# Attention scores by pairs of heads: tiles of 128 queries of one head on 64 rows of TensorE, with another loading of w_out and another order of calls

**Trace summary.** How to read it: one execution, slowest core, us unless ns; L and a number is a source line. 1 busy time by engine, 2 the same in 40 slices (tenths; PEclk the granted TensorE clock), 3 DMA queues, 4 the chain that set the end, 5 groups by cost and what they waited for, 6 DMA issues and landing times.

```text
span 715.9 us, 11263 instructions
## 1 busy us (share of the span) xinstructions
PE 701.8 (98%) x4278; PEld 645.9 (90%) x4278; DVE 416.2 (58%) x811; ACT 279.5 (39%) x657; POOL 232.1 (32%) x255
## 2 busy tenths in 40 slices
PE   6999999899999999999999999999999999999998
PEld 6788888799998999999989989899899898998986
DVE  5888878887755212277664665346664266661532
ACT  4667657776633222255522324112433034240210
POOL 1566495865740000055440333102422004340000
PEclk8999999999999999999999999999999999999999
DMA  6542432322001000011210023100122001111002
GB/s 172 156 114 80 119 90 68 107 57 57 20 1 60 1 1 0 1 60 60 60 60 1 0 74 103 59 0 0 59 88 88 0 0 59 60 57 44 15 0 73
DMA packets 44340, 37.99 MB, mean 53 GB/s; under 512 B 32912, under 2 KB 33936, under 8 KB 44304
## 3 DMA queue, kind: packets, MB, share of 16 engines
q1 hardware_dynamic: 42672, 36.18, 17.1%
q10 hardware_dynamic: 1632, 1.34, 0.6%
HBM read 35.15 MB, written 2.36 MB: 52 GB/s over the span
## 4 chain that ended last, share of the span: by engine, by line
PE 94%; DVE 2%; DMA 1%; ACT 1%; ACTq 0%; POOL 0%; SPq 0%; issue 0%
PE ps L1603 27%; PE ps L1564 25%; PE ps L1529 9%; PE ps L1544 7%; PE ps L1344 6%; PE ps L1352 4%; PE ps L1401 4%; PE ps L1448 4%; PE ps L1424 3%; PE ps L1294 1%; PE ps L1437 1%; DMA stage<-in_moe_w_out_dram 1%; PE ps L1332 1%; DVE ht_lo L975 1%; PE ps L1404 0%; ACT acc L727 0%
## 5 line engine op out<-in xcount | busy, mean ns | idle before, releaser
L1603 PE MATMUL ps<-ht_lo,ht_hi 128*128 128x512 f32 x288 | 112.2, 390 | 0.0
L1603 PE MATMUL ps<-ht_hi,ht_lo 128*128 128x512 f32 x288 | 112.2, 390 | 0.0
L1603 PE MATMUL ps<-ht_hi 128*128 128x512 f32 x288 | 112.0, 389 | 0.0
L680 POOL TENSOR_TENSOR wb_hi_too<-stage 128x512 f32<-128x512 f32 x8 | 10.4, 1298 | 245.2 <-PE ps L1564 124.9
L727 ACT ACTIVATE ht_lo_too<-ps 128x256 f32<-128x256 f32 (+1 forms) x32 | 13.1, 410 | 135.2 <-PE ps L1564 135.2
L1250 DVE SCALAR_TENSOR_TENSOR acc<-ps,dpe,acc 128x512 f32<-128x512 f32 x27 | 20.2, 750 | 76.3 <-PE ps L1603 76.3
L1603 PEld LDWEIGHTS ps<-ht_hi 128*128 128x128 f32 x288 | 54.1, 188 | 11.3
L1603 PEld LDWEIGHTS ps<-ht_hi,ht_lo 128*128 128x128 f32 x288 | 54.1, 188 | 10.9
L1603 PEld LDWEIGHTS ps<-ht_lo,ht_hi 128*128 128x128 f32 x288 | 54.1, 188 | 10.6
L727 ACT ACTIVATE ht_hi<-ps 128x384 fp32r<-128x384 f32 (+5 forms) x128 | 55.1, 454 | 21.5 <-PE ps L1424 18.0
L1220 DVE SCALAR_TENSOR_TENSOR ht_lo<-ht_lo_too,ht_hi 128x256 fp32r<-128x256 f32 (+1 forms) x96 | 53.2, 581 | 17.5 <-ACT ht_hi L944 16.3
(11 more groups left out here) (223 smaller groups left out, 1921.7 us busy)
## 6 DMA issues: line engine op xcount, KB each, us to landing
stage<-in_moe_w_dram SPq DMA_DIRECT2D x47, 512.0 KB, 3.7
q_sb<-in_q_dram SPq DMA_DIRECT2D x16, 128.0 KB, 2.4
v_sb<-in_v_dram SPq DMA_DIRECT2D x16, 128.0 KB, 2.7
out_dram<-acc SPq DMA_DIRECT2D x8, 256.0 KB, 2.0
k_sb<-in_k_dram SPq DMA_DIRECT2D x14, 128.0 KB, 2.3
stage<-in_moe_w_out_dram SPq DMA_DIRECT2D x3, 512.0 KB, 4.2
stage<-in_moe_w_dram ACTq DMA_DIRECT2D x1, 512.0 KB, 6.1
z_sb<-in_z_prev_dram SPq DMA_DIRECT2D x8, 64.0 KB, 3.4
```

Source lines behind the costliest of these rows:

```text
L1603: i_ = pe.matmul(ps[:, 4 + m % 4, :], ht[x][:, at:at + P], x2b[y][:, ff * 512:(ff + 1) * 512], start=i == 0 and (x, y) == PASSES[0], stop= ...
```

**Timings so far.**

- median of 3 runs: 719.4 us (718.53 to 719.68)
- the profiled execution: its own time, its span: 717.84 us, 715.9 us
- granted TensorE clock, mean: 0.995 of full speed
- TensorE busy: 701.8 us, 98%
- VectorE, ScalarE, GpSimd busy: 416.2 us (58%), 279.5 us (39%), 232.1 us (32%)
- chain that ended last, TensorE's share: 94%; score passes (L1401) 4% of the span

**Reference program.**

```python
scores = scale * np.matmul(q, k.transpose(0, 1, 3, 2))
scores = np.where(causal, -1e9, scores)
a = np.exp(scores - scores.max(-1, keepdims=True)); a /= a.sum(-1, keepdims=True) + 1e-09
local = np.matmul(a, v)
q_p = phi(q)                                  # where(x > 0, x, exp(x) - 1) + 1
mem_out = einsum(q_p, M_prev) / (einsum(q_p, z_prev)[..., None] + 1e-06)
x = g * mem_out + (1 - g) * local             # (1152, 512) after regrouping heads
x = ((x @ w1) * (x @ w2) @ w3) @ w_out
p = domain_probs / domain_probs.sum(-1)
out = sum(p[:, e:e+1] * (np.maximum(x @ moe2_w1[e], 0) @ moe2_w2[e]) for e in range(4))
```

**Change tried.**

- Tiles 0 to 7 become 128 queries of one head: tile i has head i % 2 and the queries of block i // 2. The two heads' tiles of one block form a group; their passes alternate, one on rows 0 to 63 of TensorE, one on rows 64 to 127, into two PSUM banks. q transposed is no longer block-diagonal for these tiles. Tile 8 (the last 64 queries of both heads) stays as it was, through rows of the load.
- A tile's maxima, exponential and normalization cover 128 (i // 2 + 1) columns in place of 64 (i + 1), and the mask covers 128 columns in place of 64.
- The four chunks of w_out are loaded at the start, side by side, into the memory of w1's parts, in place of one after the other through the two stage buffers; GpSimd makes the low part of chunks 1 and 3, VectorE that of 0 and 2.
- The last three `b_piece` results go to three PSUM banks of their own.
- All engines' lists of calls are in a new order.

```diff
-        return (0, 512, 1024, 0, 512, 1024, 0, 1024, SPLIT)[i]
+        return (0, 512, 1024, 0, 512, 1024, 512, 0, 512 + SPLIT)[i]
...
+    GROUPS = ((0, 1), (2, 3), (4, 5), (6, 7), (8,))
+    def tile_width(i):
+        return P * (i // 2 + 1) if i < NT - 1 else S
...
+        wo_raw = [w32[c % 2][:, c // 2 * 1024:(c // 2 + 1) * 1024] for c in range(4)]
...
             def load_w_out(c):
-                if c == 1:
-                    sp.wait_ge(w3_done, 2)
-                else:
-                    sp.wait_ge(wb_lo, c - 1)
-                load_stage(1 - c % 2, wo_v[c])
+                sp.wait_ge(ld_stage[0], 16)
+                sp.dma_start(wo_pair(c), wo_v[c]).then_inc(ld_wo[c], 16)
...
-            act.dma_start(stage_pair(1), wo_v[0]).then_inc(ld_stage[1], 16)
+            for c in range(3):
+                act.dma_start(wo_pair(c), wo_v[c]).then_inc(ld_wo[c], 16)
...
-            def q_part(n, a):
+            def q_part(n):
                 act.wait_ge(qT_done, n + 1)
-                if n == 0 and a == 0:
-                    act.wait_ge(q_zeroed, 1)
-                r = slice(a * D, (a + 1) * D)
-                copy(qT[0][r, :, a, :], tokens(q_bank(n), r).rearrange("p (i r) -> p i r", r=D), SCALE)\
-                    .then_inc(q_hi, 1)
+                copy(qT[0], blocks_of(q_bank(n)), SCALE).then_inc(q_hi, 1)
...
-            for x in range(2):
-                for a in range(2):
-                    i = dve.memset(f(qT[x][a * D:(a + 1) * D, :, 1 - a, :]), 0.0)
-            i.then_inc(q_zeroed, 1)
...
             def b_piece(u, c):
                 if u == 0 and c == 0:
-                    pe.wait_ge(wb_lo, 8)
+                    pe.wait_ge(wb_lo, 4)
                     pe.wait_ge(a0_copied, AHEAD)
+                elif c == 0 and b_bank(u) == W_BANK:
+                    pe.wait_ge(ab0_made, u)
                 elif c == 0:
-                    pe.wait_ge(ab0_made, u)
-                m = piece(wb, u, c)
+                    pe.wait_ge(exp_done, tiles(STEPS - 1))
+                m = piece(wb, u, c, b_bank(u))
...
-            def scores(n, i):
+            def scores(n, g):
...
-                freed = {3: 0, 4: 1, 5: 2, 6: 3, 7: 5, 8: 6}.get(i)
-                if freed is not None:
-                    pe.wait_ge(exp_done, tiles(n, freed))
-                at, w = score_place(i), (i + 1) * D
-                pieces = ((0, w),) if w <= 512 else ((0, SPLIT), (SPLIT, w))
-                for k0, k1 in pieces:
-                    for x, y in PASSES:
-                        pe.matmul(ps_flat[:, at + k0:at + k1], qT[x][:, i].rearrange("p a r -> p (a r)"),
-                                  kT[y][:, k0:k1], start=(x, y) == PASSES[0],
-                                  stop=(x, y) == (0, 0) and k1 != w)
-                pe.matmul(ps_flat[:, at + i * D:at + w], identb[:, :], maskb[:, 0:D], start=False, stop=True)\
-                    .then_inc(s_done, 1)
+                    pe.wait_ge(exp_done, tiles(n, (0, 2, 4, 6)[g - 1]))
...
+                heads = [slice(a * D, (a + 1) * D) for a in range(2)]
+                i = GROUPS[g][0]
+                w, both = tile_width(i), i < NT - 1
+                c = slice(i // 2 * P, i // 2 * P + P)
+                for x, y in PASSES:
+                    first, last = (x, y) == PASSES[0], (x, y) == (0, 0)
+                    if both:
+                        for a, r in enumerate(heads):
+                            at = score_place(i + a)
+                            pe.matmul(ps_flat[:, at:at + w], qT[x][r, c], kT[y][r, 0:w], start=first, stop=False)
+                    else:
+                        at = score_place(i)
+                        for k0, k1 in ((0, SPLIT), (SPLIT, w)):
+                            pe.matmul(ps_flat[:, at + k0:at + k1], qT[x][:, 4 * P:], kT[y][:, k0:k1], start=first,
+                                      stop=last and k1 != w)
+                for t in GROUPS[g]:
+                    at = score_place(t)
+                    mask = maskb[:, 0:P] if both else maskb[:, P:P + D]
+                    pe.matmul(ps_flat[:, at + c.start:at + w], identb[:, :], mask, start=False, stop=True)\
+                        .then_inc(s_done, 1)
```

More of the change, by code:

```diff
@@ L112, in memory_attention_two_moe_kernel @@
                [[t[:, h * T + S:h * T + S + 512] for h in range(2)] for t in xt]]
-        qT = [t[:, O_Q:O_Q + 2 * S].rearrange("p (i a r) -> p i a r", i=NT, a=2) for t in ht]
+        qT = [t[:, O_Q:O_Q + QT * P] for t in ht]
         kT = [t[:, O_K:O_K + S] for t in xt]
-        phT = [t[:, O_PH:O_PH + S] for t in ht]
+        phT = [t[:, O_PH:O_PH + QT * P] for t in ht]
         vr = [t[:, O_V:O_V + QT * P].rearrange("p (j c) -> p j c", j=QT) for t in ht]
@@ L196, in prob_place @@
             at = bank * 512 + (0 if i == 8 else j0 * P)
-            return ps_flat[:, at:at + (j1 - j0) * P].rearrange("p (j a r) -> p j a r", a=2, r=D)
+            place = ps_flat[:, at:at + (j1 - j0) * P]
+            if i < NT - 1:
+                return place.rearrange("p (j r) -> p j r", r=P)
+            return place.rearrange("p (j a r) -> p j a r", a=2, r=D)
         def prob_home(x, i, part):
             j0, j1 = parts(i)[part]
+            if i < NT - 1:
+                c, a = i // 2, i % 2
+                return pT[x][:, j0:j1, a, c * P:(c + 1) * P] if part == 0 else pT[x][:, 2:3, a, 0:P]
             if part == 0:
@@ L215, in memory_attention_two_moe_kernel @@
         ld_stage = [sem("ld_stage0"), sem("ld_stage1")]
+        ld_wo = [sem(f"ld_wo{c}") for c in range(4)]
+        wo_lo = [sem(f"s_wo{c}_lo") for c in range(4)]
         const_made = sem("const_made")
@@ L636, in w1_chunk @@
                     pool.wait_ge(w_done, FT - 1)
+                if c == 0:
+                    for s in wo_lo:
+                        pool.wait_ge(s, 1)
                 w = slice(c * 1024, (c + 1) * 1024)
@@ L768, in w_out_chunk @@
             def w_out_chunk(c):
-                loaded, count = ((ld_stage[1], 16), (ld_stage[0], 32), (ld_stage[1], 32), (ld_stage[0], 48))[c]
-                act.wait_ge(loaded, count)
-                copy(wb[0][:, c * 1024:(c + 1) * 1024], stage[1 - c % 2][:, :]).then_inc(wb_hi, 1)
+                act.wait_ge(ld_wo[c], 16)
+                copy(wb[0][:, c * 1024:(c + 1) * 1024], wo_raw[c]).then_inc(wb_hi, 1)
             def w_part(m):
@@ L1015, in ph_rest @@
                 dve.wait_ge(ph_hi, n + 1)
-                rest(phT[1], tokens(T_BANK), phT[0]).then_inc(ph_lo, 1)
+                rest(phT[1], blocks_of(T_BANK), phT[0]).then_inc(ph_lo, 1)
             def w3_rest(m, h):
@@ L1024, in w_out_rest @@
                 w = slice(c * 1024, (c + 1) * 1024)
-                rest(wb[1][:, w], stage[1 - c % 2][:, :], wb[0][:, w]).then_inc(wb_lo, 1)
+                rest(wb[1][:, w], wo_raw[c], wb[0][:, w]).then_inc(wo_lo[c], 1)
             def w_rest(m):
@@ L1070, in mask_block @@
                 dve.wait_ge(ident_made, 2)
-                dve.tensor_copy(maskb[D:P, 0:D], maskb[D:P, D:P]).then_inc(mask_made, 1)
+                for a in range(2):
+                    r = slice(a * D, (a + 1) * D)
+                    i = dve.tensor_copy(maskb[r, P:P + D], maskb[r, r])
+                i.then_inc(mask_made, 1)
             def make_gate():
@@ L1137, in _ @@
-            ab_rest(3); ab_product(7); ab_rest(4); ab_rest(5); ab_rest(6); ab_rest(7)
+            mask_block(); q_rest(0); k_rest(0); phi_sum(0); w3_rest(0, 0); w3_rest(0, 1); maxima(0, 0); maxima(0, 1)
+            w_out_rest(0); maxima(0, 2); maxima(0, 3); make_gate(); maxima(0, 4); maxima(0, 5); phi_norm(0)
+            maxima(0, 6); w_out_rest(2); maxima(0, 7); maxima(0, 8); invert_rowsums(0, 0); invert_rowsums(0, 1)
+            k_rest(1); q_rest(1); w_rest(0); w3_rest(1, 0); ph_rest(0); w3_rest(1, 1); w3_rest(2, 0)
@@ new lines, in _ @@
+            invert_rowsums(0, 2); prob_rest(0, 0, 0); prob_rest(0, 1, 0); prob_rest(0, 2, 0); prob_rest(0, 3, 0)
+            phi_sum(1); maxima(1, 0); w3_rest(2, 1); maxima(1, 1); prob_rest(0, 4, 0); prob_rest(0, 5, 0); w_rest(1)
+            maxima(1, 2); maxima(1, 3); phi_norm(1); maxima(1, 4); maxima(1, 5); prob_rest(0, 6, 0)
+            prob_rest(0, 6, 1); prob_rest(0, 7, 0); maxima(1, 6); prob_rest(0, 7, 1); prob_rest(0, 8, 0)
+            prob_rest(0, 8, 1); maxima(1, 7); maxima(1, 8); invert_rowsums(1, 0); k_rest(2); w_rest(2)
@@ new lines, in _ @@
+            invert_rowsums(1, 1); sum_rows(0, 0); q_rest(2); invert_rowsums(1, 2); w3_rest(3, 0); w3_rest(3, 1)
+            sum_rows(0, 1); w3_rest(4, 0); ph_rest(1); phi_sum(2); prob_rest(1, 0, 0); maxima(2, 0); w3_rest(4, 1)
+            prob_rest(1, 1, 0); prob_rest(1, 2, 0); maxima(2, 1); maxima(2, 2); prob_rest(1, 3, 0); prob_rest(1, 4, 0)
+            maxima(2, 3); prob_rest(1, 5, 0); maxima(2, 4); w_rest(3); phi_norm(2); prob_rest(1, 6, 0)
+            prob_rest(1, 6, 1); maxima(2, 5); maxima(2, 6); maxima(2, 7); prob_rest(1, 7, 0); prob_rest(1, 7, 1)
@@ new lines, in _ @@
```

(66 more changed lines are left out.)

422 lines of the change are left out of this document (195 added, 227 removed).

**Forecast.** The prediction took TensorE to bound the attention stage, where the change acts. From 719.4 us it took 9 for score passes, added 2 for wider work and waits, and took 2 for the start: 710.4 us, range 702 to 718.

**After the run.** New time over old: 1.0045, so close to no change.

The changed kernel takes 721.65 us (median of 20 runs, 717.51 to 726.23), the kernel before 718.84 us (20 runs, 717.58 to 719.68): a ratio of 1.0045, 95% interval 1.0028 to 1.0062. It is slower by about 2.8 us. The profiled execution took 718.48 us, its span is 716.4 us: it is the third fastest of the twenty, so its trace shows less of the loss than the median has.

A forecast was written before the change was run, and what follows sets the result against it.

The forecast's parts named there:

- 2 us taken off for wider tiles and waits: Attention stage: wider maxima, exponentials and masks, and waits on score banks turning over in fewer, larger steps, cost some 2 us.
- What the change takes off TensorE reaches the end: Attention stage up to about 220 us: TensorE, busy 49.90 of 50 us, bounds it, so its savings should shorten the kernel.
- passes wholly side by side save 13 us: Score passes: with each pair's two passes fully overlapping, a step falls from 4.6 to 3.0 us; eight steps save 13 us.
- about 9 us is likely: Score passes over eight steps: the gain taken, as no row showed passes on 64 rows, before 2 us less.
- the forecast's middle case: Score passes: weight loads go one after the other, no pair under about 0.22 us; a step 3.8 us, 6.5 us saved.
- GpSimd takes two of the low parts: Start, w_out: with the four early loads, set off against the first chunk sharing transfer engines; no net gain counted.
- the two about cancel: Start: early loads and GpSimd's low parts against a first chunk sharing the transfer engines with more traffic; net about nothing.
- 2 us of gain for the rest of the start: No zeroing of q, later chunks there sooner, and additional banks for the second products: 2 us gained.
- VectorE has about a fifth of slack: Attention stage, 150 to 200 us: VectorE is busy 38.06 of 50 us, so about a fifth is free.
- The strongest way to the other side: A pair's passes do not overlap: step 4.8 us, first product 2 us later, about 723 us; slower overall had 0.12.

**Why the prediction was wrong.**

The forecast was 710.4 us, faster by about 9 us; the kernel came out at 721.65 us against 718.84 us, slower. The main cause of the loss is the small companion of the tiling, not the tiling: two low parts of w_out went from VectorE to GpSimd. With them on VectorE again, all else of the change kept, the kernel took 716.67 us, 5.0 us less. The second is the order of loads: with the ten loads of domain_probs last in place of ahead of M_prev for step 3, it took 719.89 us, 1.8 us less; with both undone 714.29 us. The tiling alone gains 3.5 us (with the old tiles in the otherwise changed kernel 725.17 us, four executions from 723.73 to 730.43 us, so that the size is rough). The ledger by medians: 718.8 + 5.0 + 1.8 - 3.5 = 722.1, measured 721.65. In the forecast's own terms: the tiling, with 2 us taken off for wider tiles and waits, was to bring 7 us and brought 3.5; the start was to bring 2 us and cost 5.0; the order of loads was not in the sum and cost 1.8.

- **"What the change takes off TensorE reaches the end; passes wholly side by side save 13 us, about 9 us is likely."** The overlap was right and even complete: a pair of passes of 512 columns costs 0.23 us, as one pass does, and pairs of 128 columns start 0.11 us apart, so the forecast's middle case (weight loads one after the other, no pair under 0.22 us) falls too. The failing term was left out of the sum: going from 128 rows to 64 and back. The trace shows about 0.1 us more ahead of the first pair, 0.1 us between the first and the second, 0.1 us ahead of the masks; 32 groups make about 9 us. With waits taken off, a step's score calls cost 5.2 us with the old tiles (the forecast had 4.6) and 4.45 us with the new ones, these changes of rows included (the forecast had 3.0): 6 us saved over eight steps, not 13, and 3.5 us of them reached the end. With one more exit and entry in every group, at equal work, a group of 512 columns took 1.32 us in place of 0.99 and the kernel 4.5 us longer. The Trainium skill says of this, in "TensorEngine Tiling (Array Packing)", section "Key Properties", that changing the tiling mode drains TensorE; the trace agrees at the two places where the mode changes, ahead of the first pair and ahead of the masks (0.33 us each for a pass's 0.23), and gives the price. Between the first pair and the second no mode changes; what shows there is a weight load, the first pair's, which begins only with the pair itself (46.87 us) and not under the product's pass before it.

- **"GpSimd takes two of the low parts", set off with the early loads against a slower first chunk ("the two about cancel"), and 2 us of gain for the rest of the start.** This is the step with the wrong sign: handing over the low parts was given no price of its own and cost 5.0 us, and the first product started 1.3 us later besides (15.14 us for 13.87). GpSimd's two instructions take 2.40 and 2.36 us, and while each ran, a VectorE instruction of 8 or 10 columns that began after it lasted 2.34 and 2.31 us (0.16 and 0.17 us with the low parts on VectorE). Maxima stood behind them in VectorE's list, exponentials behind the maxima, and TensorE waited 1.26 and 2.88 us for score banks. Cut into eight instructions of 128 columns on GpSimd, the same work let the two end after 0.37 and 0.41 us, and the kernel took 719.61 us: the hold is by one running instruction. By the traces this undid the loss at the start as fully as the move back to VectorE did (of the attention stage's steps 0 to 7, step 2 ends at 108.9 and 109.1 us, in the changed kernel at 110.3); the 3 us between these two kernels lie in step 3 (26.8 us for 24.1), where GpSimd's work on M_prev came later and a stretch of lower clock followed. Why, is not shown. The Trainium skill has the rule in "SBUF — State Buffer", section "Who interferes with whom": a VectorE instruction with two SBUF inputs, or in a two-port mode, and a GpSimd instruction that reads SBUF shut each other out, and whichever issues first keeps the ports for its whole length. The trace agrees, 2.34 us beside 2.40.

- **"VectorE has about a fifth of slack."** True as a share (38.06 of 50 us busy), and no protection: an instruction that is held for 2.3 us delays everything behind it in a fixed list, at the place where the score banks turn over.

- **The new order of calls was not weighed at all.** Ten issues of 6.2 us in the load queue put M_prev for step 3 at 122.60 us (before at 101.95), GpSimd waited 3.3 us for it, and step 3 took 24.0 us in place of 20.7. Moving the ten loads only behind M_prev gave 722.81 us, since w2's second chunk then waited in its place (ScalarE 2.83 us, TensorE 2.62 us); behind both, step 3 took 22.0 us. For the 1.3 us that are left the trace has a reason, which no run took away: the new order puts GpSimd's low part of a w1 chunk (2.39 us) beside VectorE's 10-column product of this step, which takes 2.18 us for 0.43 before, and TensorE waits 1.54 us for a score bank, where the kernel before did not wait.

- **"The strongest way to the other side: the passes do not overlap, 723 us."** The time is near by luck, the reason is wrong: they overlap, and what cost the time is above.

- **The spread.** Twenty executions lie between 717.51 and 726.23 us, and their time goes with the mean granted clock: the ten at 0.995 or more have a median of 720.1 us, the ten below it 724.0 us. At 0.995 or more the kernel with VectorE making the low parts has 716.4 us (7 executions), that with eighths 717.7 us (3). The kernel before has 718.5 us at 0.995 or more and 719.1 us below (24 and 21 of the 45 executions beside the experiments). At that clock the changed kernel thus loses 1.6 us; the other 1.2 of the 2.8 us goes with its executions at a lower clock. Which wait of TensorE is followed by a lower clock was not tried, and so it is not shown whether these 1.2 us come of the same waits.

**What to carry to other kernels.**

Before handing an engine's work to GpSimd, look at what VectorE runs beside it: a long GpSimd instruction over SBUF can hold even a tiny VectorE instruction for its full length (2.34, 2.31 and 2.18 us here), so short pieces, or a place where VectorE's list has no TENSOR_TENSOR or TENSOR_SCALAR from SBUF to SBUF, are worth more than evened-out busy shares. Row tiling pays by the group: count the 0.25 to 0.3 us measured here for each excursion from 128 rows to 64 and back against what the group saves, and keep groups long. When a list of loads is re-ordered, follow each consumer of what was moved back; taking a cause away from in front of one load can put it in front of the next.

**What the runs showed of the hardware that was not expected.**

Not every VectorE instruction is held by GpSimd. In the changed kernel's trace the maxima, which read PSUM, last as long while GpSimd works (384 columns 0.54 to 0.56 us in eight cases, median 0.55 us in eight without), and so do the low parts that read one input from PSUM. Reductions and reciprocals from SBUF were not held either. The instructions held for 2 us were TENSOR_SCALAR and TENSOR_TENSOR with all their operands in SBUF.

Passes on the two halves of the rows run side by side even when they are not issued in turn: with all three passes of one head ahead of the three of the other, the profile still shows them starting two by two, a pair of 512 columns each 0.23 us, and the kernel took 721.45 us for 721.65. The Trainium skill, "TensorE: Matmul & The Clock Gate", section "The mechanism", says that matmuls start and end strictly in program order; here the second head's first pass starts with the first head's first, ahead of two that were issued before it. The measurement decides.

The price of an excursion to 64 rows sits in three places (ahead of the first pair, behind the first pair, ahead of the masks), about 0.1 us each, and depended little on the width: a group of 128 columns takes 0.60 us where its passes and masks alone come to about 0.45, a group of 512 takes 0.99 where they come to about 0.8, both without the 0.1 us ahead of them.
